# The token-major copy of x for the mixing: loaded as 32-row blocks and turned on VectorE, in place of TensorE transposes

## The chip, the cores and the metric

The kernel runs on one core of a Trainium2 chip. The metric is the device time of one execution in microseconds (us), which is that of this one core; the median of several executions is compared. The core has five engines that each work through their own list in order: TensorE (PE in the profile; PEld is its weight load), VectorE (DVE), ScalarE (ACT), GpSimd (POOL) and SyncE (SP), which here only issues DMAs. Semaphores tie them together.

## What is computed

Three layers in a row, all in float32. Batch is 4, sequence length 768, model width 384 (8 heads of 48), hidden width 1024.

```python
# layer 1: gated linear attention
state = alpha[:, :, t, :, None] * state + np.einsum('bhd,bhe->bhde', k[:, :, t], v[:, :, t])
y[:, :, t] = np.einsum('bhd,bhde->bhe', q[:, :, t], state)
# layer 2: mixing over tokens; x is the output of layer 1, (batch, token, model)
theta = x @ w_theta
zr, zi = x * np.cos(theta), x * np.sin(theta)
y = np.einsum('ts,bsd->btd', w_tok_r, zr) + np.einsum('ts,bsd->btd', w_tok_i, zi)
u = x + y
u = u + np.maximum(u @ w_ch, 0.0)
# layer 3
h = np.maximum(u @ w_in, 0.0)
h = h * sigmoid(conv3(h))          # 3 taps along the tokens
out = h @ w_out
```

Only layer 2 is touched.

## The kernel before

Every product of layers 2 and 3 is made of three TensorE passes on float32r operands: each operand is split into a high part (a rounding copy, on ScalarE) and a low part (the rest, on VectorE), and high x high, high x low and low x high are added up in PSUM.

**Layer 1** goes through 16 pairs of heads (`pair_step`, L232). Its result x lies transposed, model rows by tokens, and is stored in DRAM (`x_scratch`, batch x 384 rows x 768 tokens): `store` (L736 to L738) issues four DMAs a pair, each 48 rows x 384 tokens. The stores of pairs 5 to 12 are held back; they are issued by `store_late` within the mixing of batch 0: 12 at step 0, 8 at step 1, 12 at step 2 (`STORED_LATE`).

**Layer 2** works on tiles of 128 tokens, 6 a batch, 24 in all, numbered here by batch and place (tile 2 of batch 0). Its schedule is written out by hand: `mix_batch` (L343) calls places, and each engine's code fills in the places that concern it, so the order of the calls is the order of each engine's list. Per tile:

- `load` (SyncE, L754): x rows by tokens, 128 x 3 x 128, into `x_in`, a ring of three buffers. It waits until the tile three before has been turned, split and copied.
- `halve` (ScalarE, L979) and `lower` (VectorE, L1166): x into high and low part, `x_t`.
- `theta` (TensorE, L1462): nine matmuls into `theta_bank`.
- `angle` (VectorE, L1172 to L1184): theta into -pi..pi, five instructions. `sines` (ScalarE, L991 to L994): sine and cosine.
- `turn` (TensorE, L1450): three 128x128 transposes of `x_in` into the PSUM bank `x_bank`; `hold` (ScalarE, L985) copies the bank into `x_tokens`, 128 tokens x 384.
- `product` (VectorE, L1192): sine and cosine times `x_tokens`. `round_z` (ScalarE L1001, VectorE L1198): high and low part z; VectorE then also copies `x_in` into `x_all` (L1207), the copy that frees the `x_in` buffer.
- `mix` (TensorE, L1475): 36 matmuls of z with the token weights into six banks `y_bank`, added up over the 6 tiles of a batch.

Step s of a batch holds the load of tile s+3, `halve`, `hold`, `turn` and `lower` of tile s+2, theta, angle, sines, product and round_z of tile s+1, and mix of tile s. After tile 5: `sums` adds x (VectorE, L1234) and splits the sum, `end` (TensorE L1505, VectorE L1248) multiplies with w_ch; the first mix of the next batch waits for `end`. During batch 0 the step also carries the token weights: `load_weight` (SyncE, L701) loads pieces, ScalarE (L952) and VectorE (`low`, L1215) split them. The first two tiles of batch 0 are handled in `pair_tail` (L293), between the last two pairs of layer 1, and the first three x tiles are loaded by `load_first` in `pair_step(14)`.

The loop over batches 1 and 2 is a hardware loop; batches 0 and 3 are written out.

Of the kernel before, what the change touches and what calls it, by code (L numbers as in the profile page):

```python
# [11 lines left out]
ACT = mybir.ActivationFunctionType  # L12
# [11 lines left out]
HALO = 1  # L24
WIDE = HALF + 2 * HALO
# [198 lines left out]
scan_state high bring keep low theta_high theta_low compare waves refill refill_v judge place divert decide store store_half store_late halve hold turn lower theta angle sines  # L224
product round_z fill load load_first load_weight spare prepare mix sums end send join front gate split back_ff fetch""".split()
# [5 lines left out]
def program(eng, do):  # L231
# [7 lines left out]
    def pair_step(i):  # L239
        p, o = i - 1, i - 2  # L240
        do.scan_after(i)
        if o >= 0:
            do.scan_state(o)
        do.scale_k(i)
        do.spread(i)
        if i <= JUDGED_AT:
            do.cap(i)
        do.scan_before(i)
        do.scale_q(i)
        if p == JUDGED_AT:  # L250
# [12 lines left out]
        if o >= 0:  # L263
            do.inside(o, 1)
        if p >= 0:
            do.added(p)
        for n in compared_in(i):
            do.compare(n)
        if i == JUDGED_AT - 1:
            do.cap(LAST_PAIR)  # L270
        if i == LAST_PAIR:
            do.theta_high()
        if o >= 0:
            for half in range(2):
                do.bring(o, half)
                do.keep(o, half)
        do.refill(i)
        for n in range(KEPT_LATE[0]):
            for half in range(2):
                if i == STORED_FROM + 2 * n + half:  # L280
                    do.store_half(n, half)
        do.refill_v(i)
        if i == JUDGED_AT:
            do.refill_piece(0)
            do.decide()
            do.load_first(0)
            do.refill_piece(1)
            do.load_first(1)
            do.load_first(2)
        if o > KEPT_LATE[-1]:  # L290
            do.store(o)

    def pair_tail():  # L293
        p, o = PAIRS - 1, PAIRS - 2
        do.divert()
        do.scan_state(o)
        for n in range(SPLIT_EARLY, LOADED_EARLY):
            do.refill_piece(n)
# [36 lines left out]
        do.keep(p, 1)  # L335
        do.high(SPLIT_EARLY)
        do.theta(0, 1)
        do.store(p)
# [7 lines left out]
    def mix_batch(b, last=False):  # L346
        for s in range(T):
# [5 lines left out]
            tile(do.hold, b, s + 2, last)  # L353
# [71 lines left out]
def layer(nc, ctx, a_rows, k_rows, q_rows, v_rows, v_tokens, w_theta, w_tok_r, w_tok_i, w_ch, w_in, taps_in, w_out,  # L425
# [43 lines left out]
    x_in = ring("x_in", 3, [P, MODEL_TILES, P])  # L469
    x_rows = ring("x_rows", 2, [P, SEQ])  # L470
# [131 lines left out]
    x_turned, theta_made, mixed = tally("x_turned", 1, 3), tally("theta_made", 1, 1), tally("mixed", 2, 2)  # L602
    x_high, x_low, x_moved, x_kept = tally("x_high"), tally("x_low", 1, 3), tally("x_moved", 1, 1), tally("x_kept", 1, 3)
# [85 lines left out]
    def _(sp):  # L689
# [73 lines left out]
        def load(b, s):  # L763
# [69 lines left out]
        for t in stored:  # L833
# [3 lines left out]
                         load=load, load_weight=load_weight, spare=spare, prepare=prepare, end=store_u, back_ff=back_ff))  # L837
# [71 lines left out]
    def _(act):  # L909
# [164 lines left out]
        for t in (x_moved, sized, sined, cosined, z_high, *u_stored, c_high, h_done, gate_done, g_high, evacuated):  # L1074
            t.open(act)
# [4 lines left out]
                          halve=halve, hold=hold, sines=sines, round_z=round_z, load_weight=load_weight, spare=spare,  # L1080
# [3 lines left out]
    def _(dve):  # L1084
# [35 lines left out]
        def scan_before(i):  # L1120
# [6 lines left out]
            if i == 1:  # L1127
                for t in (x_low, turned_by, whole, first, second, bounded, z_done, x_kept, u_done, out_done,
# [170 lines left out]
        for u in range(3):  # L1299
# [8 lines left out]
                          divert=divert, lower=lower, angle=angles, fill=fill, product=product, theta_low=theta_low, low=low, round_z=round_z, load_weight=load_weight, sums=sums_of, end=end, spare=spare,  # L1308
# [3 lines left out]
    def _(pe):  # L1312
# [130 lines left out]
        def turn(b, s):  # L1443
            n = b * T + s
            x_got[s % 3].done(pe, b * (T // 3) + s // 3)
            x_moved.before(pe, n, 1)
            if isinstance(b, int) and b == 0 and s == 0:
                before_done.done(pe, LAST_PAIR)
# [61 lines left out]
        def join():  # L1510
            x_moved.done(pe, LAST_TILE)
            first.done(pe, LAST_TILE)
# [25 lines left out]
        for t in (x_turned, theta_made, mixed, multiplied, h_made, added_up):  # L1538
            t.open(pe)
# [6 lines left out]
        program(pe, Work(inside=inside, bring=bring, added=added, judge=judge, score=score, divert=divert, turn=turn, theta=theta,  # L1546
# [55 lines left out]
```

## Time and profile before

| | us |
|---|---|
| runs, median of 3 | 533.54 (531.12 to 534.22) |
| span of the profiled execution | 530.5 |
| TensorE busy | 522.1 |
| VectorE busy | 441.2 |
| ScalarE busy | 287.4 |
| mixing tile 0 of batch 0 starts | 95.7 |
| last x tile mixed | 316.6 |
| granted TensorE clock | full, in all 40 slices |

The span runs from the first to the last instruction of one execution. The busy time of an engine is the sum of its instructions; on TensorE it is modelled and says little about its peak. What an engine's work is worth is told by the chain of work that ended last: it is followed back from the last instruction, at each step to what released it. Layer 1 takes the first 88 us, layer 2 lasts to about 316, layer 3 to the end.

### The profile page before, as it was taken

To read this page: it belongs to the slowest core of one execution; us is meant where nothing else is said; L and a number is where in the kernel's file an instruction comes from. 1 tells how busy PE (TensorE), PEld (TensorE's weight loads), DVE (VectorE), ACT (ScalarE), POOL (GpSimd) and SP (SyncE) were. 2 spreads that over 40 slices of the span, in tenths; PEclk is the share of its full clock that TensorE was granted. 3 is DMA by queue.
4 is the path that set the end of the run, shared out by engine and by line. 5 is a ranking of instruction groups with operands and counts; after the bars stand their busy time and mean duration, and the time that the engine had idled before them with its cause. 6 is when DMAs were issued, how large, how long until landed. Compare 5 with 4: busy or idle time off the path is not lost.

```text
span 530.5 us, 11806 instructions
## 1 busy us (share of the span) xinstructions
PE 522.1 (98%) x4142; PEld 513.2 (97%) x4142; DVE 441.2 (83%) x801; ACT 287.4 (54%) x607; POOL 72.0 (14%) x65
## 2 busy tenths in 40 slices
PE   8999999999999999999999999999999999999997
PEld 7999988999999999999999999999999999999997
DVE  8999996997886759767786777999888888889874
ACT  4889887765534434444344542555555454545353
POOL 5988893000000000000000000000000000000000
PEclk9999999999999999999999999999999999999999
DMA  8999987476131020211062011202020110201011
GB/s 326 336 308 361 313 302 224 120 236 222 40 104 31 17 70 25 96 30 54 15 205 94 1 45 56 80 2 90 0 89 30 59 56 33 89 0 47 0 46 44
DMA packets 37163, 56.93 MB, mean 107 GB/s; under 512 B 3328, under 2 KB 27392, under 8 KB 37120
## 3 DMA queue, kind: packets, MB, share of 16 engines
q1 hardware_dynamic: 34000, 51.65, 29.3%
q10 hardware_dynamic: 3120, 4.72, 2.5%
q8 instruction: 26, 0.43, 0.3%
q14 instruction: 17, 0.14, 0.1%
HBM read 42.20 MB, written 14.16 MB: 106 GB/s over the span
## 4 chain that ended last, share of the span: by engine, by line
PE 92%; SPq 2%; DVE 2%; DMA 2%; issue 1%; ACT 0%; POOL 0%; DVEq 0%; ACTq 0%
PE y_bank L1475 26%; PE y_bank L1534 19%; PE theta_bank L1521 10%; PE x_bank L1521 10%; PE y_bank L1505 7%; PE theta_bank L1462 7%; PE weighed L1372 4%; PE x_sum L1330 3%; PE x_sum L1345 2%; PE turned L1357 2%; SPq L734 1%; PE x_bank L1450 1%; DMA x_in<-x_scratch 1%; PE turned L1377 1%; PE x_sum L1316 1%
## 5 line engine op out<-in xcount | busy, mean ns | idle before, releaser
L1534 PE MATMUL y_bank<-first_w,z 128*128 128x384 f32 x576 | 109.5, 335 | 0.0
L1534 PEld LDWEIGHTS y_bank<-first_w,z 128*128 128x128 f32 x576 | 101.2, 188 | 0.0
L1475 PE MATMUL y_bank<-first_w,z 128*128 128x384 f32 x432 | 78.0, 337 | 0.1
L1475 PE MATMUL y_bank<-rest_w,z 128*128 128x384 f32 x432 | 76.9, 336 | 0.0
L1475 PEld LDWEIGHTS y_bank<-first_w,z 128*128 128x128 f32 x432 | 74.5, 188 | 0.3 <-issue 0.3
L1475 PEld LDWEIGHTS y_bank<-rest_w,z 128*128 128x128 f32 x432 | 74.7, 188 | 0.0
L1045 ACT ACTIVATE out_rows<-theta_bank 128x386 f32<-128x386 f32 x32 | 15.8, 493 | 50.6 <-PE theta_bank L1521 50.5
L1275 DVE TENSOR_SCALAR x_rows<-out_rows,taps 128x384 f32<-128x384 f32 x64 | 26.8, 419 | 19.5 <-ACT out_rows L1045 19.4
L1462 PE MATMUL theta_bank<-theta_w,x_t 128*128 128x384 f32 x216 | 41.6, 336 | 0.1
L1278 DVE SCALAR_TENSOR_TENSOR x_rows<-out_rows,taps,x_rows 128x384 f32<-128x384 f32 x64 | 39.6, 619 | 2.3
L1282 DVE SCALAR_TENSOR_TENSOR z_full<-out_rows,taps,x_rows 128x384 f32<-128x384 f32 x64 | 39.6, 619 | 2.2
L1505 PE MATMUL y_bank<-u_part,channel_w 128*128 128x384 f32 x216 | 38.7, 336 | 0.0
L1462 PEld LDWEIGHTS theta_bank<-theta_w,x_t 128*128 128x128 f32 x216 | 37.7, 188 | 0.3 <-DVE x_t L1166 0.3
L1505 PEld LDWEIGHTS y_bank<-u_part,channel_w 128*128 128x128 f32 x216 | 37.3, 188 | 0.2 <-DVE u_part L1240 0.2
L1045 ACT ACTIVATE out_rows<-x_bank 128x386 f32<-128x386 f32 x32 | 15.7, 491 | 39.8 <-PE x_bank L1521 39.8
L979 ACT ACTIVATE x_t<-x_in 128x384 fp32r<-128x384 f32 x24 | 12.6, 523 | 44.9 <-PE theta_bank L1462 36.1
L1295 DVE TENSOR_TENSOR z<-x_tokens,z 128x384 fp32r<-128x384 f32 x64 | 35.3, 552 | 1.3 <-ACT z L1057 1.2
L1521 PE MATMUL theta_bank<-rest_w,in_w 128*128 128x386 f32 x176 | 36.2, 338 | 0.0
L1521 PE MATMUL x_bank<-rest_w,in_w 128*128 128x386 f32 x176 | 36.2, 338 | 0.0
L1057 ACT ACTIVATE z<-x_tokens 128x384 fp32r<-128x384 f32 x64 | 33.1, 517 | 4.8 <-DVE x_tokens L1290 4.3
L991 ACT ACTIVATE sine<-angle 128x384 f32<-128x384 f32 x24 | 12.6, 526 | 42.5 <-DVE angle L1184 42.5
L1372 PE MATMUL weighed<-q_scaled,k_scaled 64*128 64x128 f32 x384 | 31.7, 283 | 1.8 <-POOL q_scaled L855 0.9
(126 smaller groups left out, 974.9 us busy)
## 6 DMA issues: line engine op xcount, KB each, us to landing
a_in<-in_a_rows SPq DMA_DIRECT2D x15, 390.0 KB, 5.8
k_in<-in_k_rows SPq DMA_DIRECT2D x15, 384.0 KB, 5.7
q_in<-in_q_rows SPq DMA_DIRECT2D x14, 384.0 KB, 5.3
v_in<-in_v_tokens SPq DMA_DIRECT2D x16, 288.0 KB, 4.8
x_in<-x_scratch SPq DMA_DIRECT2D x24, 192.0 KB, 2.5
y<-x_all SPq DMA_DIRECT2D x7, 576.0 KB, 3.2
u_scratch<-u_sum ACTq DMA_DIRECT2D x6, 576.0 KB, 3.5
u_first<-u_scratch SPq DMA_DIRECT2D x4, 577.5 KB, 4.4
```

Source lines behind the costliest of these rows:

```text
L1045: act.activation(h[k % 4], h_bank[k % 2][:, 0:WIDE], ACT.Relu).then_inc(h_done.sem, 1)
L1057: act.activation(g[k % 4][0][:, :], gated[k % 2], ACT.Copy).then_inc(g_high.sem, 1)
L1275: dve.tensor_scalar(conv1[i], h[k % 4][:, 0:HALF], taps[:, 0, f:f + 1], None, ALU.mult).then_inc(conv1_done.sem, 1)
L1278: dve.scalar_tensor_tensor(conv2[i], h[k % 4][:, HALO:HALO + HALF], taps[:, 1, f:f + 1], conv1[i], ALU.mult, ALU.add).then_inc(conv2_done. ...
L1282: dve.scalar_tensor_tensor(conv3[i], h[k % 4][:, 2 * HALO:WIDE], taps[:, 2, f:f + 1], conv2[i], ALU.mult, ALU.add).then_inc(conv3_done.sem, 1)
L1295: dve.tensor_tensor(g[k % 4][1][:, :], gated[k % 2], g[k % 4][0][:, :].bitcast(F32), ALU.subtract).then_inc(g_low.sem, 1)
L1372: return pe.matmul(weighed[:, BLOCKS_OF.index((g, c)), :], k_scaled[p % 2][half_of(g), tokens_of(c)], q_scaled[p % 3][half_of(g), tokens_o ...
L1462: ins = pe.matmul(theta_bank[:, 0:MODEL], x_t[xp][:, d, :], theta_w[wp][:, d, :], start=i == 0 and d == 0, stop=i == 2 and d == MODEL_TILE ...
L1475: ins = pe.matmul(y_bank[2 * d + half][:, 0:HALF], z[s % 2][part][zp][:, d * P:(d + 1) * P], mixing_w(part, wp, s)[:, half_tokens(half)], ...
L1505: ins = pe.matmul(y_bank[2 * d + half][:, 0:HALF], channel_w[wp][:, c, d * P:(d + 1) * P], u_part[up][:, c, half_tokens(half)], start=i == ...
L1521: ins = pe.matmul(h_bank[k % 2][:, 0:WIDE], in_w[wp][:, d, f * P:(f + 1) * P], u_c[half][up][d], start=i == 0 and d == 0, stop=i == 2 and ...
L1534: ins = pe.matmul(out_bank[half][t][:, 0:MODEL], g[k % 4][gp][:, t * P:(t + 1) * P], out_w[wp][f], start=f == 0 and i == 0, stop=f == FF_T ...
```

## The change

The transposed copy of x is made another way. x is loaded a second time from `x_scratch`, as blocks of 32 rows by 32 tokens, so that each block lies on the 32 partitions of its tokens; one VectorE instruction then turns all 4 x 12 blocks in place of three TensorE transposes and a ScalarE copy. New buffers are `x_blocks`, a ring of three. The place `turn` and the place `hold` are removed, with the semaphores `x_turned` and `x_moved`; `flip` (VectorE) and `load_blocks` (SyncE) are new, and the load of x no longer waits for `turn`.

```diff
@@ pair_step(14)
             do.load_first(1)
             do.load_first(2)
+            do.load_blocks(0, 0)
+            do.load_blocks(0, 1)
@@ pair_tail
-        do.turn(0, 0)
         do.lower(0, 0)
         do.theta_low()
         do.theta(0, 0)
-        do.turn(0, 1)
         do.scan_state(p)
         do.low(0)
-        do.hold(0, 0)
+        do.flip(0, 0)
         do.high(1)
         do.halve(0, 1)
-        do.hold(0, 1)
         do.angle(0, 0)
@@ mix_batch, step s
             tile(do.halve, b, s + 2, last)
-            tile(do.hold, b, s + 2, last)
             if not (isinstance(b, int) and b == 0 and s == 0):
                 tile(do.theta, b, s + 1, last)
             tile(do.angle, b, s + 1, last)
             tile(do.sines, b, s + 1, last)
-            tile(do.turn, b, s + 2, last)
             tile(do.lower, b, s + 2, last)
+            tile(do.flip, b, s + 1, last)
...
                 do.load_weight(s)
                 if s in STORED_LATE:
                     do.store_late(s)
+            tile(do.load_blocks, b, s + 2, last)
@@ SyncE
-            for t in (x_turned, x_low, x_kept):
+            for t in (x_low, x_kept):
                 t.before(sp, b * T + s, 3)
             load_tile(b, s)
+
+        def load_blocks(b, s):
+
+            x_flipped.before(sp, b * T + s, 3)
+            for t in range(P // BLOCK):
+                sp.dma_start(x_blocks[s % 3][t * BLOCK:(t + 1) * BLOCK, :, :],
+                             x_scratch.rearrange("b (n p) t -> b p n t", p=BLOCK)[b, :, :, s * P + t * BLOCK:s * P + (t + 1) * BLOCK]
+                             ).then_inc(blocks_got[s % 3].sem, 16)
@@ ScalarE
-        def hold(b, s):
-            n = b * T + s
-            x_turned.done(act, n)
-            z_done.before(act, n, 2)
-            act.activation(x_tokens[s % 2][:, :], x_bank[:, 0:MODEL], ACT.Copy).then_inc(x_moved.sem, 1)
@@ VectorE
+        def flip(b, s):
+            n = b * T + s
+            blocks_got[s % 3].done(dve, b * (T // 3) + s // 3)
+            z_done.before(dve, n, 2)
+            dve.transpose(x_tokens[s % 2][:, :], x_blocks[s % 3][:, :, :].rearrange("p n t -> p (n t)")).then_inc(x_flipped.sem, 1)
+
         def product(b, s):
             n = b * T + s
             z_low.before(dve, n, 1)
-            x_moved.done(dve, n)
+            x_flipped.done(dve, n)
@@ TensorE
-        def turn(b, s):
...
-            for d in range(MODEL_TILES):
-                ins = pe.transpose(x_bank[:, d * P:(d + 1) * P], x_in[s % 3][:, d, :], ident[:, :])
-            ins.then_inc(x_turned.sem, 1)
@@ kernel
-    nc = bacc.Bacc("TRN2", target_bir_lowering=False, num_devices=1)
+    nc = bacc.Bacc("TRN2", target_bir_lowering=False, num_devices=1, dynamic_dma_scratch_size=1024)
```

The last line makes room in the on-chip memory for `x_blocks`; no instruction hangs on it.

What the change does to the lists shows at three places. The first is SyncE's list in `pair_step(14)`, from the load of the first x tile on; a number behind a name is that of the buffer, and an x4 stands for four in a row. Before:

```order
L754 DMA x_in0<-x_scratch 128x3x128
L701 DMA raw1<-in_moe_w_tok_r 128x768
L754 DMA x_in1<-x_scratch 128x3x128
L754 DMA x_in2<-x_scratch 128x3x128
L734 ISA
L734 DMA x_scratch<-x_rows1 48x384
```

And with the change:

```order
L756 DMA x_in0<-x_scratch 128x3x128
L703 DMA raw1<-in_moe_w_tok_r 128x768
L756 DMA x_in1<-x_scratch 128x3x128
L756 DMA x_in2<-x_scratch 128x3x128
L777 DMA x_blocks0<-x_scratch 32x12x32 x4
L777 DMA x_blocks1<-x_scratch 32x12x32 x4
L736 ISA
L736 DMA x_scratch<-x_rows1 48x384
```

Eight DMAs have come in between the x tiles and the stores of pair 13.

The second is SyncE's list in batch 0, where step 0 goes over into step 1: the last two of the 12 held-back stores of step 0, the load of tile 4 (`x_in1`), and the first store of step 1. Before:

```order
L734 DMA x_scratch<-late_places 48x384
L734 ISA
L734 DMA x_scratch<-late_places 48x384
L754 DMA x_in1<-x_scratch 128x3x128
L734 ISA
L734 DMA x_scratch<-late_places 48x384
```

And with the change:

```order
L736 DMA x_scratch<-late_places 48x384
L736 ISA
L736 DMA x_scratch<-late_places 48x384
L777 DMA x_blocks2<-x_scratch 32x12x32 x4
L756 DMA x_in1<-x_scratch 128x3x128
L736 ISA
L736 DMA x_scratch<-late_places 48x384
```

The four loads of tile 2's blocks now stand behind the stores and ahead of the load of tile 4.

The third is VectorE's list in step 0 of batch 0: the last instruction of `angle`, `lower`, the low part of a weight piece, `product` and `round_z`. Before:

```order
L1184 TENSOR_SCALAR angle<-angle 128x384
L1166 TENSOR_TENSOR x_t1<-x_in2,x_t0 128x384
L1215 TENSOR_TENSOR first_w01<-kept_raw1,first_w00 128x768
L1192 TENSOR_TENSOR z_full0<-x_tokens1,sine 128x384
L1192 TENSOR_TENSOR z_full1<-x_tokens1,turns 128x384
```

And with the change:

```order
L1188 TENSOR_SCALAR angle<-angle 128x384
L1170 TENSOR_TENSOR x_t1<-x_in2,x_t0 128x384
L1194 STREAM_TRANSPOSE x_tokens1<-x_blocks1 128x384
L1225 TENSOR_TENSOR first_w01<-kept_raw1,first_w00 128x768
L1202 TENSOR_TENSOR z_full0<-x_tokens1,sine 128x384
L1202 TENSOR_TENSOR z_full1<-x_tokens1,turns 128x384
```

The transpose stands ahead of the weight's low part and of both products; it is the same in the other steps, with no weight part from batch 1 on.

## Rows read from the trace of the kernel before

**Rows 1.** The page, part 1: busy us (share of the span) and instructions.

```profile
PE 522.1 (98%) x4142; PEld 513.2 (97%) x4142; DVE 441.2 (83%) x801; ACT 287.4 (54%) x607; POOL 72.0 (14%) x65
```

**Rows 2.** Line 1450 alone: duration ns min/median/max, first and last start.

```profile
L1450 PE MATMUL x_bank<-ident,x_in x72: 270/272/329, 88.3 to 296.0; 128*128 128x128 f32 x72
```

**Rows 3.** The chain that ended last, in order: start us, us, what.

```profile
97.65 1.89 SPq L734
...
110.28 2.53 DMA x_in<-x_scratch
...
113.40 6.25 PE y_bank L1475 x36
...
121.22 0.33 PE x_bank L1450 x3
121.55 6.26 PE y_bank L1475 x36
...
129.70 12.49 PE y_bank L1475 x72
...
155.03 0.33 PE x_bank L1450 x3
...
213.62 2.43 PE y_bank L1475 x14
```

**Rows 4.** SyncE's issues in order of time: start us, us, line, count.

```profile
103.87 6.30 SPq L734 DMA_DIRECT2D x_scratch<-late_places  x12
110.28 0.41 SPq L754 DMA_DIRECT2D x_in<-x_scratch  x1
...
114.84 0.41 SPq L754 DMA_DIRECT2D x_in<-x_scratch  x1
...
116.46 6.55 SPq L734 DMA_DIRECT2D x_scratch<-x_late  x12
123.21 0.41 SPq L754 DMA_DIRECT2D x_in<-x_scratch  x1
```

**Rows 5.** VectorE in order of time; brackets: idle before, and what ended it.

```profile
75.94 1.78 DVE L1113 TENSOR_TENSOR_SCAN after<-a_in,resets 128x780 f32<-128x780 f32 x1
...
90.43 0.56 DVE L1172 TENSOR_SCALAR turns<-theta_bank 128x384 f32<-128x384 f32 x1 [0.90 <-PE theta_bank L1462]
...
105.00 0.55 DVE L1172 TENSOR_SCALAR turns<-theta_bank 128x384 f32<-128x384 f32 x1
105.58 0.36 DVE L1174 TENSOR_SCALAR turns<-turns 128x384 f32<-128x384 f32 x1
...
107.90 0.95 DVE L1215 TENSOR_TENSOR first_w<-out_rows,first_w 128x768 fp32r<-128x768 f32 x1
...
109.97 1.03 DVE L1198 TENSOR_TENSOR z<-z_full,z 128x384 fp32r<-128x384 f32 x2 [0.18 <-ACT z L1001]
110.92 0.55 DVE L1207 COPY x_all<-x_in 128x384 f32<-128x384 f32 x1
...
112.24 0.55 DVE L1172 TENSOR_SCALAR turns<-theta_bank 128x384 f32<-128x384 f32 x1
```

**Rows 6.** The tiles `x_in` and `x_tokens`: duration ns min/median/max; DMA landing.

```profile
L1207 DVE COPY x_all<-x_in x24: 544/546/552, 97.3 to 310.0; 128x384 f32<-128x384 f32 x24
...
DMA to landing us min/median/max: 2.4/2.5/4.6
...
L985 ACT ACTIVATE x_tokens<-x_bank x24: 472/474/499, 89.7 to 296.5; 128x384 f32<-128x384 f32 x24
```

**Rows 7.** Stretches: busy of PE, PEld, DVE, ACT, POOL; clock, DMA share, GB/s.

```profile
162.00:164.00 2.00, 2.00 (x14) 1.97 (x14) 0.64 (x2) 0.72 (x2) 0.00 (x0) 1.00 0.34 98
359.50:364.50 5.00, 5.00 (x30) 5.00 (x29) 4.84 (x10) 3.27 (x8) 0.00 (x0) 1.00 0.73 236
```

**Rows 8.** VectorE at two batch edges, in order of time.

```profile
153.24 1.48 DVE L1248 SCALAR_TENSOR_TENSOR u_sum<-y_bank,u_sum 128x384 f32<-128x384 f32 x3
...
211.47 1.48 DVE L1248 SCALAR_TENSOR_TENSOR u_sum<-y_bank,u_sum 128x384 f32<-128x384 f32 x3
```

More of the change, by code:

```diff
@@ L24 @@
 HALO = 1
+BLOCK = 32
 WIDE = HALF + 2 * HALO
@@ L223 @@
 PLACES = """refill_piece score scan_after scale_k spread cap by_token inside scan_before scale_q mask mask_late select added
-scan_state high bring keep low theta_high theta_low compare waves refill refill_v judge place divert decide store store_half store_late halve hold turn lower theta angle sines
-product round_z fill load load_first load_weight spare prepare mix sums end send join front gate split back_ff fetch""".split()
+scan_state high bring keep low theta_high theta_low compare waves refill refill_v judge place divert decide store store_half store_late halve flip lower theta angle sines
+product round_z fill load load_first load_blocks load_weight spare prepare mix sums end send join front gate split back_ff fetch""".split()
 Work = namedtuple("Work", PLACES, defaults=[nothing] * len(PLACES))
@@ L469, in layer @@
     x_in = ring("x_in", 3, [P, MODEL_TILES, P])
+    x_blocks = ring("x_blocks", 3, [P, MODEL // BLOCK, BLOCK])
     x_rows = ring("x_rows", 2, [P, SEQ])
@@ L601, in layer @@
     x_got = [tally(f"x_got{i}", 16) for i in range(3)]
-    x_turned, theta_made, mixed = tally("x_turned", 1, 3), tally("theta_made", 1, 1), tally("mixed", 2, 2)
-    x_high, x_low, x_moved, x_kept = tally("x_high"), tally("x_low", 1, 3), tally("x_moved", 1, 1), tally("x_kept", 1, 3)
+    blocks_got = [tally(f"blocks_got{i}", 16 * (P // BLOCK)) for i in range(3)]
+    theta_made, mixed = tally("theta_made", 1, 1), tally("mixed", 2, 2)
+    x_high, x_low, x_flipped, x_kept = tally("x_high"), tally("x_low", 1, 3), tally("x_flipped", 1, 3), tally("x_kept", 1, 3)
     turned_by, whole, first, second, bounded = (tally(x, 1, 1) for x in ("turned", "whole", "first", "second", "bounded"))
@@ L836, in _ @@
         program(sp, Work(refill_piece=refill_piece, refill=refill, refill_v=refill_v, decide=decide, store=store, store_half=store_half, store_late=store_late, load_first=load_first,
-                         load=load, load_weight=load_weight, spare=spare, prepare=prepare, end=store_u, back_ff=back_ff))
+                         load_blocks=load_blocks, load=load, load_weight=load_weight, spare=spare, prepare=prepare, end=store_u, back_ff=back_ff))
         stored[0].done(sp, BATCH - 1)
@@ L1073, in _ @@
         act.activation(unused[:, :], state_decay[0][:, 0, ENTERED:], ACT.Copy)
-        for t in (x_moved, sized, sined, cosined, z_high, *u_stored, c_high, h_done, gate_done, g_high, evacuated):
+        for t in (sized, sined, cosined, z_high, *u_stored, c_high, h_done, gate_done, g_high, evacuated):
             t.open(act)
@@ L1079, in _ @@
         program(act, Work(by_token=by_token, mask_late=mask_late, keep=keep, spread=spread, cap=cap, high=high, theta_high=theta_high, compare=compare, waves=waves,
-                          halve=halve, hold=hold, sines=sines, round_z=round_z, load_weight=load_weight, spare=spare,
+                          halve=halve, sines=sines, round_z=round_z, load_weight=load_weight, spare=spare,
                           prepare=prepare, sums=sums_of, send=send, fetch=fetch, front=front, gate=gating, split=split, back_ff=back_ff))
@@ L1127, in scan_before @@
             if i == 1:
-                for t in (x_low, turned_by, whole, first, second, bounded, z_done, x_kept, u_done, out_done,
+                for t in (x_low, x_flipped, turned_by, whole, first, second, bounded, z_done, x_kept, u_done, out_done,
                           c_low, conv1_done, conv2_done, conv3_done, gated_done, z_low, g_low, in_low):
@@ L1307, in _ @@
         program(dve, Work(scan_after=scan_after, scan_before=scan_before, place=place, mask=mask, scan_state=scan_state,
-                          divert=divert, lower=lower, angle=angles, fill=fill, product=product, theta_low=theta_low, low=low, round_z=round_z, load_weight=load_weight, sums=sums_of, end=end, spare=spare,
+                          divert=divert, lower=lower, flip=flip, angle=angles, fill=fill, product=product, theta_low=theta_low, low=low, round_z=round_z, load_weight=load_weight, sums=sums_of, end=end, spare=spare,
                           prepare=prepare, fetch=fetch, front=front, gate=gating, split=split))
@@ L1510, in join @@
         def join():
-            x_moved.done(pe, LAST_TILE)
             first.done(pe, LAST_TILE)
@@ L1536, in back_ff @@
                 ins.then_inc(added_up.sem, 1)
-        for t in (x_turned, theta_made, mixed, multiplied, h_made, added_up):
+        for t in (theta_made, mixed, multiplied, h_made, added_up):
             t.open(pe)
@@ L1545, in _ @@
         pe.wait_ge(dve_const, N_DVE_CONST)
-        program(pe, Work(inside=inside, bring=bring, added=added, judge=judge, score=score, divert=divert, turn=turn, theta=theta,
+        program(pe, Work(inside=inside, bring=bring, added=added, judge=judge, score=score, divert=divert, theta=theta,
                          mix=mix, end=end, join=join, front=front, back_ff=back_ff))
```

5 lines of the change are left out of this document (removed).

## The prediction

> **What bounds the kernel now.** I read four views in this order. The page's busy times first: TensorE is busy for 98% of the span, VectorE for 83% [rows 1]. The chain of work that ended last then says which share counts: from 113 us on it is TensorE without a break, and each transposing of a tile stands in it with 0.33 us between theta and mixing: three transposes, whose own 272 ns overlap [rows 2, 3]. So from there a microsecond off TensorE is a microsecond off the end, as long as nobody else becomes late. Before 113 us the chain runs elsewhere: it waits for one x tile, and that tile waited for SyncE's queue [rows 3, 4]. This is the third view, the issues of SyncE in order of time. During the mixing of batch 0 SyncE issues DMAs back to back: 12 stores in 6.30 us, the load of tile 4 at 110.28, 8 stores, the load of tile 5 at 114.84, two weight pieces, 12 stores, the load of the next tile at 123.21. The fourth view is VectorE's order of time: in batch 0 it too has hardly a gap, and a step takes 7.25 us (105.00 to 112.24) beside TensorE's 8.15 (121.55 to 129.70) [rows 3, 5]. In batches 1 to 3 it has gaps.
>
> **TensorE's transposes and ScalarE's copies go.** 24 tiles by 0.33 us are 7.9 us off TensorE. 24 copies by 474 ns go from ScalarE [rows 6], which is not in the chain of those stretches; I value them at nothing.
>
> **VectorE's transpose comes.** Its instruction is not in this trace. Nearest is the plain copy of the same 128x384 floats, 546 ns, 0.47 from start to start [rows 5, 6]. Below it lies the one-input tensor_scalar, 0.36; above it the scan, 1.78 us for 780 columns, which is 0.88 for 384 [rows 5, 6]. I take 0.47, since a transpose also moves one operand and computes nothing. The Trainium skill prices it in two places: "VectorE: DVE Perf Modes", The three transpose paths, gives 311 ns for 128x128 in bf16, and its Microarchitecture Reference, section 3.8, one element per cycle per lane. The second would put it at the copy's duration; three times 311 ns, an estimate from the first, would be 0.93 us, and the sum some 3 us higher. No row here shows either.
>
> **The loads of blocks come.** Four DMAs per tile, each of 32 partitions by 12 pieces of 128 bytes: 384 packets a DMA, 1536 a tile. The x tile today is 384 packets of 512 bytes: in a stretch where it is alone the DMA engines are busy 0.34 of 2.00 us, which is 0.34 x 2.00 x 16 / 384 = 28 ns a packet [rows 7]. For 768 packets of 1536 bytes it is 0.73 x 5.00 x 16 / 768 = 76 ns [rows 7]. The line through both gives 10 ns at 128 bytes, and a small packet can hardly cost more than the four times larger one: 10 to 28 ns, so 96 packets on each of 16 engines are 1.0 to 2.7 us a tile. An x tile lands 2.5 us after its issue, 0.7 of it transfer, so 1.85 is fixed [rows 6]. The four issues take 0.46 each (0.41 and the gap). If issue is the limit, the last DMA lands at 3 x 0.46 + 0.25 + 1.85 = 3.5 us after the first issue, if transfer is, at 1.85 + 2.7 = 4.6. I take **3.9**.
>
> The row gives 0.7 us for a 192 KB tile. The Trainium skill, "DMA: Bandwidth & Descriptors", Measured, says that transfers under 64 KB are dominated by descriptors and lists 0.95 us for 64 KB (DMAs issued from GpSimd). By that four 48 KB DMAs would need up to 3.8 us, the blocks would land at 5.6, and the sum would be about 539. What it would do here is rival A below.
>
> **Where these loads stand in SyncE's queue decides.** The first eight (tiles 0 and 1) are issued behind the three x tiles at 84.4, and delay stores and pieces 2 and 3 by some 3.7 us; what they carry is split only a step or more later, so that is covered. Tile 0's blocks land at about 89.3 to 91; VectorE is idle for 0.90 us until 90.43 [rows 5], and TensorE, rid of the transposes ahead of it, ends theta sooner. Zero, at most +1.
>
> Tile 2's blocks are issued behind the 12 stores, that is at 110.28, where the load of tile 4 stands today. But VectorE wants them at 107.90, ahead of the low part of a weight, and it works in order. They land at 110.28 + 3.9 = 114.2, the transpose ends at 114.65. From the low part's start to the first finished z are 2.7 us (107.90 to about 110.6) [rows 5], so mixing of tile 2 starts at 117.35 instead of 113.40: +3.95. TensorE is idle for that.
>
> Then SyncE: 110.28, plus 4 x 0.46, plus the 4.56 us that it needs today to the next tile, plus 4 x 0.46 for tile 3's blocks, makes 118.5 for the load of tile 5 (today 114.84). VectorE's x copy, which frees that buffer, ends at 114.65 + 3.57 = 118.2, just in time. From there to the end of the next 12 stores are 8.17 us today (114.84 to 123.01) [rows 4]: tile 4's blocks are issued at 126.7 and land at 130.6; the transpose ends at 131.05 and mixing of tile 4 starts at 133.75 instead of 129.70: +4.05. Tile 3's blocks, issued at 116.7, are there in time.
>
> From there VectorE is late by itself: no theta stands between mixing tile 4 and tile 5, so TensorE asks again after 6.24 us, while VectorE's step is 7.25 + 0.47 = 7.72. Tile 5 starts at 141.45 instead of 135.94: **+5.5**. Between that and the first mixing of batch 1 (155.03 + 0.33 = 155.36 [rows 3]) lie 19.42 us today. TensorE would need 18.76 without two transposings, but VectorE goes through the edge of the batch without a gap, and the mixing waits for its last u_sum, which ends at 154.72 [rows 8]; with 0.47 more that is 155.19, and the stretch takes 19.31. So **+5.4** at 155.3.
>
> Behind that the saving is real: nine of the 24 tiles' transposes stood before, 15 are left, 15 x 0.33 = 4.95. At the two further batch edges VectorE's u_sum ends at 212.95 + 0.47 = 213.42 and mixing starts at 213.5 instead of 213.62 [rows 3, 8], so 0.14 is gained instead of 0.66: 2 x 0.52 = 1.04 lost. Inside the batches the transpose falls where VectorE waits for ScalarE's sine anyway. Together **-3.9**.
>
> **Sum:** +5.4 - 3.9 = +1.5 us on a span of 530.5. The span lies 3.0 under the median of the runs, 533.54, and 0.6 under the fastest; I add the difference to the median: **535.0**.
>
> **Rivals.**
> A, dear packets: the small packets cost more than the large ones (46 ns, 4.4 us a tile). Then tile 2's and tile 4's blocks land 2.35 us later each, the first enters by SyncE's wait for the x copy (120.55 instead of 118.5, 2.05), and tile 0's blocks hold VectorE for some 1.5: 1.5 + 2.05 + 2.35 + 1.5 = 7.4, about 541. Against it: 512-byte packets are as fast as they are. For it: no row has 128-byte packets in number, nor one DMA engine fed with that many. It decides from 0.6 us a tile above my 3.9 (it enters twice).
> B, dear transpose: 0.88 instead of 0.47. It enters at tiles 2, 4 and 5 and at three edges, 6 x 0.41 = 2.5: 537.5.
> C, the other side: the loads hardly wait. SyncE's queue is not a law of this order: one store ahead of the load of tile 3 was issued in 1.89 us instead of 0.31 [rows 3], for which I see no reason; without it the whole queue is 1.6 us earlier, and blocks at 3.5 us save 0.4 twice: -0.9, 532.6. If besides half of the waiting for tile 4 goes, it is 530.5, faster. Were no block ever waited for, the most is 7.9 less three edges of 0.5 = 6.4: 527. For it speaks that TensorE is the chain for most of the mixing.
>
> **Chances.** A measurement of this kernel tells about 0.5%, 2.7 us, from no change. The forecast with its neighbourhood (531 to 536.2) 0.50, A 0.26, B 0.11, C as faster 0.13. Faster 0.13, same 0.50, slower 0.37. Range 531.5 to 541.5: the packet prices alone give 534 to 537, B and most of A lie in it, and of C what is not faster.
>
> **What would show it.** In the changed profile: TensorE idle before y_bank at tiles 2 and 4 of batch 0, with VectorE's transpose waiting for the DMA x_blocks and landings near 4 us; no such waits in batches 1 to 3; steps of theta and mixing 7.8 us apart there instead of 8.15; the transpose near 0.55 us. Wrong I am if the transpose never waits (C), if it waits in batches 1 to 3 as well or its DMAs take over 4.6 us to land (A), or if VectorE has no gap left in those batches (B).

## The result: 0.6% slower, and the profile after

The changed kernel takes 535.13 us in the median (534.04 to 538.51, 20 runs), the kernel before, timed beside it, 532.15 (531.12 to 534.30, 20 runs). The ratio is 1.0058, 95% interval 1.0047 to 1.0069. In the profiled execution the span is 533.4 us where it was 530.5, so the +2.9 can be looked for in the trace.

First the page of the changed kernel: parts 1, 4 and 5. In part 5 the columns are busy us, mean ns, idle before.

```profile
PE 518.3 (97%) x4070; PEld 507.9 (95%) x4070; DVE 452.8 (85%) x825; ACT 278.6 (52%) x583; POOL 72.0 (13%) x65
...
PE 80%; DVE 9%; SPq 5%; issue 3%; DMA 2%; ACT 1%; DVEq 0%; POOL 0%; ACTq 0%
...
L1475 PE MATMUL y_bank<-first_w,z 128*128 128x384 f32 x432 | 79.7, 342 | 6.3 <-DVE z L1208 4.8
```

TensorE lost 72 instructions against [rows 1], as meant. But the mixing's y_bank now has 6.3 us of idle time ahead of it. Next the new tile `x_blocks`: the DMAs that load it, the transpose that reads it, its landings (duration ns min/median/max, first and last start).

```profile
L777 SPq DMA_DIRECT2D x_blocks<-x_scratch x96: 318/435/806, 84.7 to 294.5; - x96
...
L1194 DVE STREAM_TRANSPOSE x_tokens<-x_blocks x24: 565/572/579, 89.6 to 309.5; 128x384 f32<-128x384 f32 x24
its engine sat idle before it (us, times) until:
  DMA x_blocks<-x_scratch: 6.1, 2
...
DMA to landing us min/median/max: 2.0/2.4/5.1
```

VectorE waited for blocks exactly twice, 6.1 us in all. Where that was, its order of time tells (start, duration, in brackets the idle time before), with SyncE's issues of the same stretch behind it.

```profile
113.35 0.58 DVE L1194 STREAM_TRANSPOSE x_tokens<-x_blocks 128x384 f32<-128x384 f32 x1 [5.03 <-DMA x_blocks<-x_scratch]
```

```profile
103.66 6.04 SPq L736 DMA_DIRECT2D x_scratch<-late_places  x12
109.74 1.99 SPq L777 DMA_DIRECT2D x_blocks<-x_scratch  x4
111.83 0.41 SPq L756 DMA_DIRECT2D x_in<-x_scratch  x1
112.43 3.86 SPq L736 DMA_DIRECT2D x_scratch<-late_places  x8
116.33 2.01 SPq L777 DMA_DIRECT2D x_blocks<-x_scratch  x4
118.45 0.41 SPq L756 DMA_DIRECT2D x_in<-x_scratch  x1
...
120.05 5.99 SPq L736 DMA_DIRECT2D x_scratch<-x_late  x12
126.08 2.01 SPq L777 DMA_DIRECT2D x_blocks<-x_scratch  x4
```

These answer to [rows 4]. The load of tile 5, at 114.84 before, is issued at 118.45. SyncE issues without a break, and each tile adds 2.0 us to what it has to issue. TensorE in the same stretch, and at the next batch's edge:

```profile
110.09 1.73 PE L1462 MATMUL theta_bank<-theta_w,x_t 128*128 128x384 f32 x9
116.59 8.77 PE L1475 MATMUL y_bank<-first_w,z 128*128 128x384 f32 x36 [4.78 <-DVE z L1208]
...
126.77 6.40 PE L1475 MATMUL y_bank<-rest_w,z 128*128 128x384 f32 x36
...
134.57 6.41 PE L1475 MATMUL y_bank<-rest_w,z 128*128 128x384 f32 x36
141.94 6.51 PE L1475 MATMUL y_bank<-rest_w,z 128*128 128x384 f32 x36 [0.97 <-DVE z L1208]
...
161.50 6.53 PE L1475 MATMUL y_bank<-first_w,z 128*128 128x384 f32 x36 [0.36 <-DVE u_sum L1258]
```

The first mixing of batch 1 starts at 161.50, in the kernel before at 155.36 (155.03 + 0.33 [rows 3]): +6.1. The mixing of all batches ends at 319.52 and ended at 316.63: +2.9. So 3.25 us come back in batches 1 to 3, and what follows the mixing is alike. One row was in nobody's sum: tile 2's mixing takes 8.77 us and not 6.5. The stretches around it (columns as in [rows 7]) say why:

```profile
114.00:116.00 2.00, 0.00 (x0) 0.00 (x0) 1.82 (x4) 0.67 (x2) 0.00 (x0) 0.69 0.66 204
116.00:120.00 4.00, 3.41 (x11) 3.44 (x12) 3.90 (x8) 2.15 (x4) 0.00 (x0) 0.50 0.50 101
120.00:122.00 2.00, 2.00 (x9) 2.00 (x8) 1.97 (x5) 1.25 (x3) 0.00 (x0) 0.60 0.88 230
122.00:126.00 4.00, 4.00 (x25) 4.00 (x24) 3.77 (x7) 2.72 (x5) 0.00 (x0) 1.00 0.87 308
```

TensorE stood idle for 4.78 us until 116.59. Within that time the granted clock fell to 0.50, the lower of its two levels (1.2 of 2.4 GHz), stayed there while the mixing ran, and was back at 1.00 by 122.

### The profile page after: what moved, and what is told of

It reads as the page before. It is cut to its first block, busy times and chain, and to the rows that moved or that the text cites. A ratio compares the mean times of both kernels' runs of the same rounds, so it can differ in the third digit from the quotient of the medians.

```text
span 533.4 us, 11828 instructions
## 1 busy us (share of the span) xinstructions
PE 518.3 (97%) x4070; PEld 507.9 (95%) x4070; DVE 452.8 (85%) x825; ACT 278.6 (52%) x583; POOL 72.0 (13%) x65
## 2 busy tenths in 40 slices
DMA packets 75565, 61.67 MB, mean 116 GB/s; under 512 B 41728, under 2 KB 65792, under 8 KB 75520
## 4 chain that ended last, share of the span: by engine, by line
PE 80%; DVE 9%; SPq 5%; issue 3%; DMA 2%; ACT 1%; DVEq 0%; POOL 0%; ACTq 0%
PE y_bank L1475 22%; PE y_bank L1533 19%; PE theta_bank L1520 10%; PE x_bank L1520 9%; PE theta_bank L1462 4%; PE weighed L1382 4%; PE x_sum L1340 3%; PE y_bank L1505 3%; SPq L736 3%; PE x_sum L1355 2%; DVE u_sum L1258 2%; PE turned L1367 2%; SPq L777 1%; DVE u_sum L1244 1%; DVE u_part L1250 1%
## 5 line engine op out<-in xcount | busy, mean ns | idle before, releaser
L1533 PEld LDWEIGHTS y_bank<-first_w,z 128*128 128x128 f32 x576 | 101.2, 188 | 0.0
L1475 PEld LDWEIGHTS y_bank<-first_w,z 128*128 128x128 f32 x432 | 77.1, 193 | 8.1 <-issue 6.8
```

The lines of the kernel that those rows point to most:

```text
L1475: ins = pe.matmul(y_bank[2 * d + half][:, 0:HALF], z[s % 2][part][zp][:, d * P:(d + 1) * P], mixing_w(part, wp, s)[:, half_tokens(half)], ...
L1533: ins = pe.matmul(out_bank[half][t][:, 0:MODEL], g[k % 4][gp][:, t * P:(t + 1) * P], out_w[wp][f], start=f == 0 and i == 0, stop=f == FF_T ...
```

## The experiments

What has to be explained are two amounts: +6.1 us at the first mixing of batch 1, and a gain behind it that is 3.25 and not the 4.95 that the transposes alone would give. Eight kernels were run. Here are all of them at one glance. "Start" is the first mixing of batch 1 in TensorE's order of time (which lets a mixing begin beside the end of the turning: 155.12 for the kernel before, where the chain has 155.36); "batch 0" is that start less the start of the first mixing of all (95.74 for the kernel before, 95.62 for the changed one); "rest" is the span less the start. All three are from the one profiled execution.

| kernel | median us | ratio to before, 95% interval | span | start | batch 0 | rest |
|---|---|---|---|---|---|---|
| before | 532.15 | | 530.5 | 155.12 | 59.4 | 375.4 |
| changed | 535.13 | 1.0058 [1.0047, 1.0069] | 533.4 | 161.50 | 65.9 | 371.9 |
| blocks first | 534.97 | 1.0046 [1.0027, 1.0064] | 535.5 | 163.53 | 67.6 | 372.0 |
| blocks first, edge moved | 533.94 | 1.0031 [1.0009, 1.0054] | 531.8 | 160.76 | 64.3 | 371.0 |
| no block loads | 527.97 | 0.9932 [0.9910, 0.9955] | 526.0 | 154.07 | 58.5 | 371.9 |
| TensorE kept busy | 534.73 | 1.0050 [1.0031, 1.0069] | 533.1 | 161.25 | 65.9 | 371.9 |
| edge moved | 533.88 | 1.0035 [1.0023, 1.0047] | 532.6 | 161.57 | 65.0 | 371.0 |
| before, with loads unread | 535.94 | 1.0077 [1.0061, 1.0093] | 533.7 | 158.26 | 62.6 | 375.4 |
| blocks by ScalarE's queue | 529.48 | 0.9948 [0.9935, 0.9961] | 528.5 | 155.88 | 58.7 | 372.6 |
| the same, edge moved | 528.18 | 0.9932 [0.9919, 0.9945] | 526.5 | 154.25 | 58.1 | 372.3 |

The last column already says much: with the blocks issued by SyncE, the rest depends on two things alone, who turns x (375.4 against 371.9) and where the transpose stands at the edge (371.9 against 371.0). Everything else is in the start.

Two cautions on the start. The executions differ by up to 1.8 us before any block is loaded: the first x tile's load is issued at 82.20 with TensorE kept busy and at 84.04 with the blocks on ScalarE's queue. "Batch 0" leaves that out. And the profiled execution isn't always a typical one: that of "blocks first" took 537.26 us, the slowest of eight and 2.3 above their median, and that of "blocks by ScalarE's queue" 530.36, the slowest of five.

**Are the loads the cost?** This kernel leaves them out; its transpose reads `x_in`, so that VectorE's work is the same.

```diff
-            do.load_blocks(0, 0)
-            do.load_blocks(0, 1)
...
-            tile(do.load_blocks, b, s + 2, last)
...
-            blocks_got[s % 3].done(dve, b * (T // 3) + s // 3)
+            x_got[s % 3].done(dve, b * (T // 3) + s // 3)
...
-            dve.transpose(x_tokens[s % 2][:, :], x_blocks[s % 3][:, :, :].rearrange("p n t -> p (n t)"))
+            dve.transpose(x_tokens[s % 2][:, :], x_in[s % 3][:, :, :].rearrange("p a t -> p (a t)"))
```

> The changed kernel without the loads of blocks: VectorE's transpose reads the x tile itself, so x_tokens holds wrong numbers. Everything else as changed. It prices the loads: theory Q says 526 to 527, as with the block loads at the head of the step, within 1 us; theory P says that this one is faster than that one by 2 us or more.

Measured: 527.97 us, ratio 0.9932. The loads cost 533.4 - 526.0 = 7.4 us of span, all of it ahead of batch 1 (start 154.07 instead of 161.50). The transpose alone, with its blocks for nothing, would be a gain of 4.2 us (527.97 beside 532.14).

**Does it matter where in the step the blocks stand?** The same loads, issued at the head of each step, ahead of the x tile.

```diff
         for s in range(T):
+            tile(do.load_blocks, b, s + 2, last)
             tile(do.load, b, s + 3, last)
...
-            tile(do.load_blocks, b, s + 2, last)
```

> The changed kernel, with the four block loads of a tile issued at the head of the step, ahead of the x tile, and no longer behind the held-back stores. Theory Q (place in SyncE's queue): the transposes of tiles 2 and 4 of batch 0 no longer wait for DMAs, the 5.0 and 1.0 us go, TensorE's clock does not fall at 114 us; span about 526 to 527, ratio to the kernel before 0.992. Theory P (price of 1536 small packets a tile, or their crowding with the other DMAs): the waits only move, ratio stays above 1.000.

Measured: 534.97 us, ratio 1.0046. The expectation failed (theory Q's 526 to 527), and it is the most instructive miss. The two waits that I had seen are gone. Others have come, one engine further. In this kernel's order of time, ScalarE, then VectorE, then TensorE:

```profile
116.77 0.53 ACT L989 ACTIVATE x_t<-x_in 128x384 fp32r<-128x384 f32 x1 [3.80 <-DMA x_in<-x_scratch]
...
136.84 0.84 ACT L962 ACTIVATE rest_w<-out_rows 128x768 fp32r<-128x768 f32 x1 [6.54 <-DMA out_rows<-in_moe_w_tok_i]
```

```profile
138.13 0.56 DVE L1170 TENSOR_TENSOR x_t<-x_in,x_t 128x384 fp32r<-128x384 f32 x1 [4.15 <-ACT x_t L989]
```

```profile
141.84 8.47 PE L1475 MATMUL y_bank<-rest_w,z 128*128 128x384 f32 x35 [5.44 <-DVE z L1208]
```

And its SyncE, which had issued the 12 stores at 103.66 in the changed kernel:

```profile
106.00 5.87 SPq L736 DMA_DIRECT2D x_scratch<-late_places  x12
111.92 2.01 SPq L777 DMA_DIRECT2D x_blocks<-x_scratch  x4
114.03 0.41 SPq L756 DMA_DIRECT2D x_in<-x_scratch  x1
...
122.23 7.59 SPq L736 DMA_DIRECT2D x_scratch<-x_late  x12
129.87 2.00 SPq L777 DMA_DIRECT2D x_blocks<-x_scratch  x4
```

The blocks are in time, but what now stands behind them is not: an x tile, and the pieces of the mixing weight. So it isn't the place of this one load that costs, it is the length of SyncE's queue in batch 0. That became the new theory: everything that SyncE issues there is wanted soon, so whatever is put first, something else is 2 us later for each tile.

One part of this execution's start is another thing. After the 5.44 us of idle time TensorE's granted clock is 0.50 from 140 to 146 us, and this mixing takes 8.47 us instead of 6.5. It is the batch's last, for which the sums wait, so these 2 us are on the path.

**The other place where VectorE is on the path: the batch's edge.** There the next batch's first transpose stands in front of u_sum, for which the mixing waits. Moving it ahead of the sums, first with the blocks at the head of the step:

```diff
             if s == T - 1:
+                tile(do.flip, b, s + 1, last)
                 do.mix(b, s)
...
-            tile(do.flip, b, s + 1, last)
+            if s < T - 1:
+                tile(do.flip, b, s + 1, last)
```

> As the run with the block loads at the head of the step, and at the last step of a batch the transpose of the next batch's first tile is put ahead of the sums, where VectorE is idle. Theory: at each of three batch edges the 0.31 to 0.37 us idle and the refill behind it go, the first mixing of a batch starts 0.5 to 0.8 us earlier: 2 us less than the other run, ratio 0.988. Rival: something else is late at the edge as well (ScalarE's rounding of z), then less than 0.5 us of it comes.

Measured: 533.94 us, ratio 1.0031. The rest falls from 372.0 to 371.0, and no idle time is left ahead of the first mixing of a batch. The absolute forecast failed with that of the kernel above. Then the same move alone, with the blocks where the change has them:

> The changed kernel, with one move: at the last step of a batch VectorE turns the next batch's first tile ahead of the six sums (x_sum, u_sum) and not behind them. Everything else, the block loads on SyncE's queue among it, stays. Theory (the edge adds its transpose to the path, and TensorE's refill after that idle): each of three edges loses its idle of 0.31 to 0.37 us before the first mixing and the 0.28 us that this mixing takes longer after an idle; 3 x 0.62 = 1.9 us less than the changed kernel's 535.1, so 533.3, a ratio of 1.002 to the kernel before. Rival (the edge is bound by something else that arrives with it): no change, 535.1, ratio 1.0055, with the idle named by another releaser.

Measured: 533.88 us, ratio 1.0035, so 1.25 less than the changed kernel and not 1.9. The theory stands, its size was a little high: a batch takes 56.5 us from mixing to mixing, where the changed kernel has 57.0 (192.83 to 249.82). These are this kernel's mixings of the last two tiles of batches 1 and 2:

```profile
192.90 12.64 PE L1478 MATMUL y_bank<-rest_w,z 128*128 128x384 f32 x72
...
249.42 12.64 PE L1478 MATMUL y_bank<-rest_w,z 128*128 128x384 f32 x72
```

So each of the two later edges gives 0.5, and the rest falls by 0.9. The first edge gives as much: from tile 5's mixing to the next batch's are 19.10 us (142.47 to 161.57) and not 19.56. It isn't seen in this execution's start, since tile 5 began 0.5 us later than in the changed kernel's. What the expectation had too high was the refill: the idle time at the edges is gone, but a batch's first mixing still takes 6.34 to 6.43 us in the chain, where the others take 6.24.

**Does the fallen clock cost anything at the end?** While TensorE waits for tile 2's z it multiplies something that nobody reads. Idle before the mixing is then 0.78 us.

```diff
+            if first_batch and s == 2:
+                for i in range(26):
+                    pe.matmul(x_bank[:, 0:MODEL], theta_w[0][:, 0, 0:P], theta_w[0][:, i % MODEL_TILES, :], start=True, stop=True)
```

> The changed kernel, with 26 matmuls into the free bank x_bank ahead of the mixing of tile 2 of batch 0, 4.5 us of work that nobody reads, so that TensorE is busy while it waits for z. The granted clock should stay at 1.00 there and the mixing of tile 2 take 6.5 us instead of 8.8. Theory: the clock cost nothing at the end, since the chain runs over SyncE's queue to tile 4's blocks and VectorE: span within 0.5 us of 533.4. Rival: the fallen clock is the reason that the result is above the forecast: 1.5 to 2.3 us less.

Measured: 534.73 us, ratio 1.0050, intervals overlapping with those of the changed kernel; start 161.25 instead of 161.50, and batch 0 as long as there (65.9). The clock stays up:

```profile
116.85 6.48 PE L1475 MATMUL y_bank<-first_w,z 128*128 128x384 f32 x36 [0.78 <-DVE z L1208]
```

```profile
116.00:120.00 4.00, 3.22 (x19) 3.18 (x19) 3.75 (x8) 2.41 (x5) 0.00 (x0) 1.00 0.55 107
```

So 2.3 us less in tile 2's mixing bring 0.3 us at the end by the spans, 0.4 by the medians, which is within the noise. The changed kernel's chain of that stretch goes from SyncE's queue over tile 4's blocks to VectorE, and TensorE's slow mixing lies beside it. That holds for this kernel and this place only, as "blocks first" and the next kernel show.

**SyncE's queue, or the packets?** Two kernels tell these apart. The first is the kernel before, with the block loads at the change's places in SyncE's program and nobody to read them. TensorE and ScalarE do all that they did.

```diff
+            do.load_blocks(0, 0)
+            do.load_blocks(0, 1)
...
+            tile(do.load_blocks, b, s + 2, last)
```

> The kernel before, with TensorE's transposes and ScalarE's copies in place, plus the block loads of the changed kernel at the same places of SyncE's queue, which nobody reads. Theory (SyncE's queue in batch 0 is the bound; nobody waits for the blocks here, but x tiles, weight pieces and the held-back stores behind them are issued 2.0 us later for each tile): the loads cost 1 to 3 us, 533.5 to 535, ratio 1.003 to 1.006, and waits for x_in or a weight piece appear in batch 0. Rival (the 75 000 packets themselves slow everything that moves): the whole difference between the changed kernel and the one without the loads, 7 us, 539, ratio 1.013, spread over all batches.

Measured: 535.94 us, ratio 1.0077, +3.9 us: above the 1 to 3 that I had expected of the queue, and half of what dear packets would give. The place decides. Rows of this kernel; the last two answer to 187.70 and 303.99 in the kernel before, so both lie 3.15 later:

```profile
114.58 0.90 PE L1466 MATMUL x_bank<-ident,x_in 128*128 128x128 f32 x3 [2.74 <-DMA x_in<-x_scratch]
115.13 7.67 PE L1491 MATMUL y_bank<-first_w,z 128*128 128x384 f32 x36
...
190.85 12.75 PE L1491 MATMUL y_bank<-rest_w,z 128*128 128x384 f32 x72
...
307.13 12.64 PE L1491 MATMUL y_bank<-rest_w,z 128*128 128x384 f32 x72
```

All of it is lost by batch 1; the blocks of 16 more tiles, loaded behind that, cost nothing. And the wait is for an x tile that was issued behind four block DMAs, at 111.94 and not at 110.28: 1.66 us of queue. It landed 2.60 us later, before 2.53, so the packets don't slow what is on the path. The other 1.5 are the clock: the granted one is 0.50 from 115 to 117, and the turning and the mixing behind the wait take longer by that (7.67 us for the mixing instead of 6.5). Here TensorE is the chain, so it counts, and it is why the loads cost more than I had expected.

The second is the changed kernel with tile 2 and all later ones issued from ScalarE's queue, behind its copy of the same tile's high part. The bytes and packets are the same.

```diff
             tile(do.halve, b, s + 2, last)
+            tile(do.load_blocks, b, s + 2, last)
...
-            tile(do.load_blocks, b, s + 2, last)
...
+            x_flipped.before(act, b * T + s, 3)
+            for t in range(P // BLOCK):
+                act.dma_start(x_blocks[s % 3][t * BLOCK:(t + 1) * BLOCK, :, :],
```

> The changed kernel with the block loads of tile 2 on issued from ScalarE's queue, behind its high-part copy of the same tile, where it idles 2.6 us for VectorE's angle; the first two tiles' loads stay on SyncE. The same bytes and packets move. Theory (SyncE's issue queue in batch 0 is the bound, whose entries grew by 2.0 us for each tile): the waits of batch 0 go, and the time falls to that of the kernel that loads no blocks, 528 to 530, ratio 0.992 to 0.996, first mixing of batch 1 at 155 to 157. Rival (the packets and their landing are the cost, whoever issues them): 533 to 536, ratio 1.002 to 1.007.

Measured: 529.48 us, ratio 0.9948. It is now faster than the kernel before. Its SyncE, and ScalarE:

```profile
112.14 0.41 SPq L756 DMA_DIRECT2D x_in<-x_scratch  x1
112.74 3.86 SPq L736 DMA_DIRECT2D x_scratch<-late_places  x8
116.70 0.41 SPq L756 DMA_DIRECT2D x_in<-x_scratch  x1
```

```profile
114.82 1.95 ACTq L996 DMA_DIRECT2D x_blocks<-x_scratch  x4
117.21 0.53 ACT L1004 ACTIVATE sine<-angle 128x384 f32<-128x384 f32 x1 [1.87 <-DVE angle L1197]
```

The four issues fall into time in which ScalarE waits for VectorE's angle anyway. SyncE gets from one x tile to the next in 4.56 us, as in [rows 4], and VectorE's transposes wait for no DMA. The same 61.67 MB in the same 75,565 packets, 5.65 us faster: it was the queue of the issuing engine. Batch 0 takes 58.7 us, and 58.5 with no block loads at all, so next to nothing is left of the loads there. The blocks land no sooner than on SyncE's queue (2.3 us in the median, 2.4 there).

The Trainium skill has a rule for each side. "DMA: Bandwidth & Descriptors", Issuing engines are not separate DMA queues, says that starting DMAs on several engines only saves the sequencer's time, usually small beside the DMA itself; "Perfetto Trace Analysis", DMA Optimizations, says that balancing DMAs across the engines that can issue them may help where an engine looks busy with issuing. The trace bears the second out, and of the first the mechanism but not the "small": 2.0 us of issue a tile stand beside a transfer of some 1.3.

Both together, the loads on ScalarE's queue and the transpose moved at the edge:

> The block loads on ScalarE's queue and the move at the batch's edge together. Theory: the two add, 1.9 us less than the loads on ScalarE's queue alone: 526 to 528, ratio 0.988 to 0.993. Rival (VectorE's 7.7 us step is the bound of the mixing, so that what the edge gives is waited away at the next step): the same time as with ScalarE's queue alone, within 0.5 us.

Measured: 528.18 us (528.04 to 529.00), ratio 0.9932 [0.9919, 0.9945]. That is 4 us faster than the kernel before and 7 faster than the changed one, and as fast as the kernel that loads no blocks (0.9932), which hasn't the move. The move gives 1.3 here too, and not the 1.9 of the expectation. What is left of the loads is in the rest, 372.3 instead of 371.0. One piece of its chain, and the late mixing behind it:

```profile
270.48 3.09 ACTq L999
...
276.37 6.52 PE y_bank L1487 x36
```

One single issue took 3.09 us there (the median is 0.367). ScalarE's sine stood behind it for 5.05 us, VectorE's product waited 3.33 for the sine, and TensorE 0.91 for z. Why one issue takes so long stays open, as it does for the store that took 1.89 us on SyncE before [rows 3].

## Why the prediction was right

I had said 535.0, and that the saving on TensorE is real and is lost in batch 0 to SyncE's queue. The mechanism held: the kernels without the queue's load are 0.5 to 0.7% faster than before. That the number fits to 0.1 us is luck. My sum was +1.5 on 533.54, the median of three runs. The kernel before has 532.15 in 20 runs, 1.4 less, and the change measured +3.0 (+2.9 in the spans), 1.4 more than my sum. The two errors cancel. Step by step:

| step | predicted | measured |
|---|---|---|
| transpose, start to start | 0.47 (0.36 to 0.88) | 0.50, 572 ns long |
| four issues for a tile | 1.84 | 2.0 |
| a 128-byte packet | 10 to 28 ns | about 13 |
| blocks of tile 2 issued | 110.28 | 109.74 |
| mixing of tile 2 | 117.35 | 116.59 |
| load of tile 5 issued | 118.5 | 118.45 |
| blocks of tile 4 issued | 126.7 | 126.08 |
| mixing of tile 4 | 133.75 | 134.57 |
| mixing of tile 5 | 141.45 | 141.94 |
| first mixing of batch 1 | 160.8 (+5.4) | 161.50 (+6.1) |
| gain from there to the end of the mixing | -3.9 | -3.25 |

For the packet, a stretch from 168 to 172 us of the changed kernel has a DMA share of 0.49: 0.49 x 4.00 x 16 = 31.4 us of the 16 engines' time. One x tile of 384 packets at 28.3 ns takes 10.9 of it, so the 1536 small ones take 20.5, or 13 ns each.

```profile
168.00:172.00 4.00, 4.00 (x25) 4.00 (x24) 2.14 (x5) 0.53 (x1) 0.00 (x0) 1.00 0.49 98
```

That is rival A's answer: at 13 ns a tile is 1.3 us of transfer, far from the 4.4 that it needed, and the landings have a median of 2.4 us. By my own sign, over 4.6 us to land, tile 4's blocks spoke for A: they took 4.9 (below). But they didn't do so for their price, and A's other sign, waits in batches 1 to 3, didn't come. The table in the Trainium skill's "DMA: Bandwidth & Descriptors", Measured, which is for DMAs issued from GpSimd and would have put the sum at 539, is not borne out by these rows.

Rival B fell with the 572 ns. It is the copy's 546 [rows 6] and a little, in line with one element per cycle and lane in the Trainium skill's "Vector Engine (DVE) Microarchitecture Reference", section 3.8, and not with three times the 311 ns of "VectorE: DVE Perf Modes", The three transpose paths.

Rival C, in which the loads hardly wait, is what the two kernels with ScalarE's queue show: 529.5, and 528.2 with the edge moved, where its best case, no block ever waited for, was priced at 527. It was a true description of another kernel: of that in which SyncE doesn't issue the blocks. Its price was too good, though: 6.4 us below the kernel before, where the one without block loads is 4.2 below. It took all 24 transposings as lying in the chain. By batch 1 nine of them are gone, 3.0 us less half a microsecond for the edge, and batch 0 is only 0.9 shorter (58.5 for 59.4).

Where it was off, by terms of the sum:

The landing. At the first mixing of batch 1 the loss was 0.7 above my +5.4. I had one value for the blocks, 3.9 us from the first issue to the last landing. Tile 2's took 3.6, tile 4's 4.9 (126.08 to 130.99). In the chain of the changed kernel that is this piece, and what it holds up:

```profile
127.62 3.35 DMA x_blocks<-x_scratch
130.99 0.59 DVE x_tokens L1194
...
138.79 0.50 DVE x_tokens L1194
```

The last of the four DMAs needed 3.35 us to land where the median is 2.4. That gives 0.5 at tile 5 (141.94 for 141.45), since SyncE was half a microsecond earlier than I had it. From tile 4's transpose to tile 5's VectorE takes 7.7 us (130.99 to 138.71), as forecast. The other 0.25 come between tile 5 and batch 1, 19.56 us for my 19.31; they are the longer mixing of the last point.

The clock. Its fall in tile 2 had no place in my working. It cost 2.3 us in tile 2's mixing and next to nothing at the end, as the kernel that keeps TensorE busy shows. I had that right by luck. It also hid a wait that I had forecast: TensorE should have stood idle ahead of tile 4's mixing, but came late itself and began it right behind theta. Its second wait was ahead of tile 5's (0.97 us). With TensorE kept busy there are 1.33 us of idle time ahead of tile 4.

The gain behind. It is 3.25 and not 3.9, and the term that was mis-sized is 15 x 0.33: it took the mixings themselves as unchanged. In the chain a mixing that begins out of a wait is longer. These are pieces of the changed kernel's chain, a batch's first mixing, its second, and the next batch's first:

```profile
161.50 6.53 PE y_bank L1475 x36
...
169.59 6.24 PE y_bank L1475 x36
...
218.49 6.53 PE y_bank L1475 x36
```

And the first mixings of the same two batches in the kernel before, where TensorE comes to them without a wait:

```profile
155.36 6.27 PE y_bank L1475 x36
...
213.62 6.25 PE y_bank L1475 x36
```

The third batch edge has 6.51 for 6.26. In order of time the changed kernel's mixing without a wait ahead of it begins 0.16 us before its theta ends in the chain (169.43 and 169.59); behind a wait no such overlap is left. That is 3 x 0.26 = 0.8 us, of which the other mixings, each up to 0.03 shorter than before, give some back. The edges themselves were priced well: from the last tiles' mixing (192.99, 249.98) to the next batch's first are 25.50 and 25.59 us where they were 25.68 and 25.66, so 0.25 gained for my 0.28. The same 0.26 is in tile 5's mixing of batch 0, 6.51 in the chain for 6.25. So the missing term, a mixing that starts out of a wait, is 0.25 of the loss in batch 0 and 0.65 behind it; the late landing is the other 0.5.

What the prediction didn't say, though it was in its rows, is how general the queue's law is. It named tile 2's and tile 4's blocks as late. It didn't say that moving them within that queue wouldn't help, and I believed the opposite when I moved them to the head of the step. Two places were tried; that no other place helps is argued from the queue having no gap, and not shown.

## What to carry to other kernels

Look at an issuing engine's own order of time as at any engine's: if it issues without a break and all that it issues is wanted soon, then four more DMAs a tile make something late by their issue time. Moving them within the queue only changed who waits, at the two places tried; moving them to the queue of an engine that is idle at that point took nearly all of the cost away, at the same bytes. A wait can cost more than its length: where it lets TensorE's clock fall and TensorE is then the chain, the work behind it is slower too (1.5 us on 1.66 in the kernel with unread loads), and where another engine is the chain it costs nothing (here). And price a change in two amounts, the start-up stretch and the steady rest: here one lost 6.1 us and the other won 3.25, and only the difference shows in the time. Compare the difference with the difference: a base taken from three runs was off by as much as the sum.

## What the runs showed of the hardware

- VectorE's transpose of 128x384 floats in 32x32 blocks takes 572 ns (565 to 579), hardly more than a copy's 546.
- An issue of these block loads costs SyncE about 0.5 us (2.0 for four, median 435 ns each) and ScalarE about the same (1.95 for four at 114.82; median 367 ns each), but single issues take up to 3.09 us.
- 128-byte packets in DRAM to SBUF loads take about 13 ns each on a DMA engine where 512-byte ones take 28 (both worked out from stretches of a trace), so a tile in packets a quarter as long takes about twice the transfer time (1.3 for 0.7 us).
- Around 4.78 us of idle time TensorE's granted clock was at 0.50 from 115 to 121.5 us, and its mixing took 8.77 us instead of 6.5; with 26 matmuls in that gap it stayed at 1.00.
- A mixing of 36 matmuls that starts out of a wait counts 6.51 to 6.53 us in the chain, one that follows other matmuls 6.24 to 6.27.
